# Experts' rows fetched by quarters of 128 columns and turned on VectorE

## The edit

From tile 2 on, the rows come as eight gathers of 128 rows by 128 columns: partition 32i + t of `xq[:, r, 4*half + n, :]` gets column quarter i of the row that stood at place 32n + t of that half. VectorE then turns blocks of 32x32 into `xt` in SBUF, four transposes of 256 columns per tile, and ScalarE and VectorE split `xt` as they did the PSUM banks. Chunk c of the contraction now holds columns 4p + c, so `e_w1` is loaded in that order and the two turns that stay on TensorE (tiles 0 and 1) read every fourth column. Gate and token have a table `meta_rows` and two gathers per tile. The quarter row numbers are made once, through a small table in DRAM.

```diff
-    x_rows = nc.dram_tensor("x_rows", (N + 1, ROWW), F32).ap()
+    x_rows = nc.dram_tensor("x_rows", (N + 1, DM), F32).ap()
+    x_quarters = x_rows.rearrange("n (a c) -> (n a) c", a=QUARTERS)
+    meta_rows = nc.dram_tensor("meta_rows", (N + 1, 2), F32).ap()
+    acc_rows = nc.dram_tensor("acc_rows", (P, EK), F32).ap()
...
-        ew1_v = e_w1.rearrange("e (c p) f -> e p c f", p=P)
+        ew1_v = e_w1.rearrange("e (p c) f -> e p c f", p=P)
... SyncE, after store_meta(B):
+            sp.wait_ge(rows_ready, 1)
+            sp.dma_start(acc_rows, acc[:, :]).then_inc(acc_out, 16)
+            sp.wait_ge(acc_out, 16)
+            for i in range(QUARTERS):
+                sp.dma_start(iq[Q * i:Q * (i + 1), :, :],
+                             acc_rows.rearrange("(g t) e -> t g e", t=Q)).then_inc(iq_in, 16)
... GpSimd:
+            def bring_meta(r, rows=N + 1):
+                for half in range(2):
+                    n = 2 * r + half
+                    pool.indirect_dma_start(
+                        out=xm[:, r, half, :], out_offset=None, in_=meta_rows[0:rows, :],
+                        in_offset=bass.IndirectOffsetOnAxis(ap=idx_c[:, n:n + 1], axis=0)).then_inc(
+                            meta_in[r], 16)
...
+            pool.tensor_scalar(iq[:, :, :], iq[:, :, :], float(QUARTERS), q_row[:, 0:1], ALU.mult,
+                               ALU.add).then_inc(iq_made, 1)
 
             def gather(t, r):
...
-                for half in range(2):
-                    n = 2 * r + half
-                    pool.wait_ge(rows_ready, 1)
-                    pool.wait_ge(idx_copied, t)
+                pool.tensor_copy(idx_c[:, 2 * r:2 * r + 2], acc[:, bass.ds(col, 2)])
+                pool.tensor_copy(idx_q[:, r, :, :], iq[:, :, bass.ds(col, 2)]).then_inc(idx_copied, 1)
+                pool.wait_ge(rows_ready, 1)
+                pool.wait_ge(idx_copied, t)
+                for g in range(W // Q):
+                    half, n = g // QUARTERS, g % QUARTERS
                     pool.indirect_dma_start(
-                        out=xg[:, n, :], out_offset=None, in_=x_rows,
-                        in_offset=bass.IndirectOffsetOnAxis(ap=idx_c[:, n:n + 1], axis=0)).then_inc(
-                            gathered[n], 16)
+                        out=xq[:, r, g, :], out_offset=None, in_=x_quarters,
+                        in_offset=bass.IndirectOffsetOnAxis(ap=idx_q[:, r, n, half:half + 1], axis=0)).then_inc(
+                            quarters_in[r], 16)
+                bring_meta(r)
... TensorE:
-            def turn_x(t, r, rounds):
+            def turn_x(t):
                 pe.wait_ge(ident_made, 1)
                 for half, bank in enumerate(xt_banks):
-                    pe.wait_ge(gathered[2 * r + half], 16 * rounds)
+                    pe.wait_ge(gathered[2 * t + half], 16)
+                    rows = xg[:, 2 * t + half, :].rearrange("p (k c) -> p c k", c=KC)
                     for n in range(KC):
-                        mm = pe.transpose(bank[:, n, :], xg[:, 2 * r + half, n * P:(n + 1) * P],
-                                          ident[:, :])
+                        mm = pe.transpose(bank[:, n, :], rows[:, n, :], ident[:, :])
                 mm.then_inc(xg_turned, 1)
...
             def step(t, r, s, more):
                 mul_h(t, runs)
-                if more:
-                    turn_x(t + 1, 1 - r, s + 1 + r)
                 mul_y(t, runs)
... ScalarE, in place of hi_xt from tile 2 on:
+            def hi_turned(t):
+                act.wait_ge(xg_turned, t + 1)
+                for n in range(2):
+                    act.activation(xth[:, 2 * n:2 * n + 2, :], xt[:, 2 * n:2 * n + 2, :],
+                                   ACT.Copy).then_inc(xth_ready, 1)
... VectorE:
+            def turn_rows(t, r, rounds):
+                rows = xq[:, r, :, :].rearrange("p g (k c) -> p c g k", c=KC)
+                dve.wait_ge(quarters_in[r], 16 * (W // Q) * rounds)
+                dve.wait_ge(xtl_ready, 2 * t)
+                for n in range(KC):
+                    ins = dve.transpose(xt[:, n, :].rearrange("p (g t) -> p g t", t=Q),
+                                        rows[:, n, :, :])
+                ins.then_inc(xg_turned, 1)
+            def lo_turned(t, r, rounds, stored):
+                for n in range(2):
+                    dve.wait_ge(xth_ready, 2 * t + n + 1)
+                    cs = slice(2 * n, 2 * n + 2)
+                    dve.tensor_tensor(xtl[:, cs, :], xt[:, cs, :], xth[:, cs, :].bitcast(F32),
+                                      ALU.subtract).then_inc(xtl_ready, 1)
+                take_meta(r, rounds + 1, stored)
...
             def step(t, r, s, more):
                 lo_ht(t)
                 if more:
+                    turn_rows(t + 1, 1 - r, s + r)
                     next_lo(t, r, s)
                 gate_y(t, r)
```

More of the change, by code:

```diff
@@ L66 @@
 HALF = N // 2
-ROWW = DM + 2
+QUARTERS = DM // P
 XW = DM + E
@@ L199, in build @@
         assert place["at"] <= 126 * KB, place["at"]
-        xg = at("xg", 0, [P, 4, ROWW], F32)
+        xg = at("xg", 0, [P, 4, DM], F32)
         e1h = at("e1h", 8 * KB + 256, [P, 2, KC, 512], F32R)
@@ L208, in build @@
         xtl = at("xtl", 80 * KB + Q, [P, KC, W], F32R)
+        xq = at("xq", 25 * KB, [P, 2, W // Q, P], F32)
+        xt = at("xt", 56 * KB, [P, KC, W], F32)
+        q_row = at("q_row", 33 * KB, [P, 1], F32)
+        idx_q = at("idx_q", 33 * KB + Q, [P, 2, QUARTERS, 2], U32)
+        iq = at("iq", 112 * KB, [P, QUARTERS, EK], F32)
         stage = at("stage", 131 * KB, [P, 4, 2048], F32)
@@ L226, in build @@
         num = small("num", [1, E])
+        xm = small("xm", [P, 2, 2, 2])
         assert place["at"] <= 112 * KB, place["at"]
@@ L347, in build @@
         xg_turned = sem("xg_turned")
+        acc_out = sem("acc_out")
+        iq_in = sem("iq_in")
+        iq_made = sem("iq_made")
+        quarters_in = [sem(f"quarters_in{n}") for n in range(2)]
+        meta_in = [sem(f"meta_in{n}") for n in range(2)]
         xth_ready = sem("xth_ready")
@@ L479, in _ @@
             sp.wait_ge(zero_made, 2)
-            sp.dma_start(x_rows[PAD_ROW:PAD_ROW + 1, 0:DM], pb[0][0:1, 0:DM]).then_inc(pad_stored, 16)
-            sp.dma_start(x_rows[PAD_ROW:PAD_ROW + 1, DM:DM + 2], meta[0:1, 0, :]).then_inc(pad_stored, 16)
+            sp.dma_start(x_rows[PAD_ROW:PAD_ROW + 1, :], pb[0][0:1, 0:DM]).then_inc(pad_stored, 16)
+            sp.dma_start(meta_rows[PAD_ROW:PAD_ROW + 1, :], meta[0:1, 0, :]).then_inc(pad_stored, 16)
             for m in range(2):
@@ L515, in store_meta @@
                 sp.wait_ge(gate_ready, b + 1)
-                dst = x_rows[MAIN * b:MAIN * (b + 1), DM:DM + 2].rearrange("(g r) c -> r g c", r=P)
+                dst = meta_rows[MAIN * b:MAIN * (b + 1), :].rearrange("(g r) c -> r g c", r=P)
                 sp.dma_start(dst, meta[:, :, :]).then_inc(meta_stored, 16)
@@ L534, in _ @@
                 sp.wait_ge(xr_ready, 2 * (t + 1))
-                sp.dma_start(x_rows[P * t:P * (t + 1), 0:DM], xr[:, g % 2, 0:DM]).then_inc(x_stored[g % 2], 16)
+                sp.dma_start(x_rows[P * t:P * (t + 1), :], xr[:, g % 2, 0:DM]).then_inc(x_stored[g % 2], 16)
                 if t + RING < NG:
@@ L676, in _ @@
                         gathered[n], 16)
+            bring_meta(0, MAIN * (B - 1))
             for half in range(2):
@@ L685, in _ @@
                         gathered[n], 16)
+            bring_meta(1)
+            pool.wait_ge(acc_added, STAGES)
+            for i in range(QUARTERS):
+                pool.memset(q_row[Q * i:Q * (i + 1), :], float(i)).then_inc(iq_made, 1)
+            pool.wait_ge(rows_ready, 1)
+            pool.wait_ge(iq_in, 16 * QUARTERS)
+            pool.wait_ge(iq_made, QUARTERS)
+            pool.tensor_scalar(iq[:, :, :], iq[:, :, :], float(QUARTERS), q_row[:, 0:1], ALU.mult,
+                               ALU.add).then_inc(iq_made, 1)
             def gather(t, r):
@@ L691, in gather @@
                 col = pool.value_load(col_i[0:1, bass.ds(t, 1)], min_val=0, max_val=EK - 2)
-                pool.tensor_copy(idx_c[:, 2 * r:2 * r + 2], acc[:, bass.ds(col, 2)]).then_inc(idx_copied, 1)
-                for half in range(2):
-                    n = 2 * r + half
-                    pool.wait_ge(rows_ready, 1)
-                    pool.wait_ge(idx_copied, t)
+                pool.wait_ge(iq_made, QUARTERS + 1)
+                pool.wait_ge(rows_ready, 1)
+                pool.tensor_copy(idx_c[:, 2 * r:2 * r + 2], acc[:, bass.ds(col, 2)])
+                pool.tensor_copy(idx_q[:, r, :, :], iq[:, :, bass.ds(col, 2)]).then_inc(idx_copied, 1)
+                pool.wait_ge(rows_ready, 1)
+                pool.wait_ge(idx_copied, t)
+                for g in range(W // Q):
+                    half, n = g // QUARTERS, g % QUARTERS
                     pool.indirect_dma_start(
-                        out=xg[:, n, :], out_offset=None, in_=x_rows,
```

(38 more changed lines are left out.)

## What the kernel has to compute

```python
N, D, E, F = 4608, 512, 8, 1024
logits = x @ w_gate + modality_bias[modality_id]
e_idx = np.argmax(logits, axis=1)
...                                       # gate_w: softmax value of the chosen expert
for e in range(E):
    mask = e_idx == e
    if not mask.any():
        continue
    h = np.maximum(x[mask] @ w1[e], 0.0)
    out[mask] = gate_w[mask, None] * (h @ w2[e])
```

## Baseline

| | |
|---|---|
| time, median of 3 runs | 1188.93 us (1187.56 to 1189.38) |
| profiled execution, its own time | 1191.04 us |
| its span in the trace | 1189.3 us |
| PE busy | 1154.7 us, 97% of the span |
| DVE busy | 641.3 us, 54% |
| ACT busy | 397.3 us, 33% |
| POOL busy | 404.3 us, 34% |
| granted TensorE clock, mean | 0.996 |
| software DMA queue (gathers, scatters) | 6400 packets, 20.50 MB |

### Profiler output for the unedited kernel

The page is one execution under the profiler, slowest core; times in us unless marked ns, Lnnn a source line. Parts: engine busy times, 40 slices in busy tenths (PEclk is TensorE's granted clock), DMA queues, the critical chain, the costliest instruction groups (busy, mean ns, idle before and its releaser), DMA issues.

```text
span 1189.3 us, 29760 instructions
## 1 busy us (share of the span) xinstructions
PE 1154.7 (97%) x12126; PEld 1083.7 (91%) x12127; DVE 641.3 (54%) x1228; ACT 397.3 (33%) x906; POOL 404.3 (34%) x385
## 2 busy tenths in 40 slices
PE   8899989999999999999999999999999999999996
PEld 7678879999999999999999999998998999899895
DVE  0799688898987974753444557622222252222222
ACT  1566455555555541333223224111111141111110
POOL 2355866777766645550000000211211212121111
PEclk9999999999999999999999999999999999999998
DMA  9755362644726414345555555241111101111111
GB/s 349 266 173 149 100 198 78 201 121 148 197 79 200 102 44 125 107 133 140 134 138 135 135 163 176 70 179 45 46 51 35 44 27 55 44 52 45 35 48 41
DMA packets 99890, 137.12 MB, mean 115 GB/s; under 512 B 16835, under 2 KB 66115, under 8 KB 99780
## 3 DMA queue, kind: packets, MB, share of 16 engines
q1 hardware_dynamic: 40340, 78.77, 22.4%
q10 hardware_dynamic: 53040, 36.29, 10.8%
q0 software_dynamic: 6400, 20.50, 5.4%
HBM read 92.99 MB, written 43.06 MB: 114 GB/s over the span
## 4 chain that ended last, share of the span: by engine, by line
PE 55%; DVE 0%; POOL 0%; issue 0%; DMA 0%; ACT 0%; ACTq 0%; POOLq 0%; DVEq 0%
PE ab L728 6%; PE x2p L727 6%; PE ab L727 6%; PE ab L729 6%; PE x2p L729 6%; PE x2p L728 6%; PE rt L728 6%; PE rt L727 6%; PE rt L729 6%; PE sct L916 1%; PE ab L907 0%; DMA out<-y_out,tok_c 0%; DVE gl L1537 0%; POOL gst L635 0%; DVE kb L1511 0%
## 5 line engine op out<-in xcount | busy, mean ns | idle before, releaser
L728 PE MATMUL ab<-xtl,e1h 128*128 128x256 f32 x608 | 170.7, 281 | 0.0
L727 PE MATMUL ab<-xth,e1h 128*128 128x256 f32 x608 | 169.6, 279 | 0.0
L729 PE MATMUL ab<-xth,e1l 128*128 128x256 f32 x608 | 169.3, 278 | 0.0
L1400 ACT ACTIVATE hth<-ab 128x512 fp32r<-128x512 f32 x76 | 45.4, 597 | 333.9 <-PE ab L729 316.7
L707 POOL DMA_INDIRECT out<-y_out,tok_c x38 | 38.4, 1010 | 319.6 <-DVE y_out L2019 319.0
L1998 DVE SCALAR_TENSOR_TENSOR htl<-ab,hth 128x512 fp32r<-128x512 f32 x76 | 52.4, 691 | 156.2 <-ACT hth L1400 151.6
L728 PEld LDWEIGHTS ab<-xtl,e1h 128*128 128x128 f32 x608 | 114.5, 188 | 0.7
L727 PEld LDWEIGHTS ab<-xth,e1h 128*128 128x128 f32 x608 | 114.1, 188 | 1.0 <-issue 0.4
L729 PEld LDWEIGHTS ab<-xth,e1l 128*128 128x128 f32 x608 | 114.3, 188 | 0.0
L1085 ACT ACTIVATE pb<-pb,rc 128x72 f32<-128x72 f32 x320 | 83.2, 347 | 58.9 <-DVE rc L1472 58.9
L727 PE MATMUL ab<-xh,wh 128*128 128x256 f32 x336 | 96.4, 287 | 4.2 <-DVE kb L1511 2.9
(11 more groups left out here) (229 smaller groups left out, 3346.5 us busy)
## 6 DMA issues: line engine op xcount, KB each, us to landing
gr<-g_rows SPq DMA_DIRECT2D x36, 512.0 KB, 4.4
kv<-in_v SPq DMA_DIRECT2D x24, 512.0 KB, 4.9
qt<-in_q ACTq DMA_DIRECT2D x38, 256.0 KB, 3.3
kv<-in_k SPq DMA_DIRECT2D x16, 576.0 KB, 5.4
g_rows<-gst ACTq DMA_DIRECT2D x72, 128.0 KB, 2.8
g_rows<-gst ACTq DMA_DIRECT2D x36, 256.0 KB, 3.3
x_rows<-xr SPq DMA_DIRECT2D x36, 256.0 KB, 4.1
stage<-in_moe_w SPq DMA_DIRECT2D x8, 1024.0 KB, 10.5
```

Of the source, the lines that this page charges most:

```text
L727: pe.matmul(outp, lh, rh, start=first, stop=False)
L728: pe.matmul(outp, lh, rl, start=False, stop=False)
L729: return pe.matmul(outp, ll, rh, start=False, stop=last)
L1400: act.activation(hth[:, 2 * n:2 * n + 2, :].rearrange("p f n -> p (f n)"), ab[n // 2][:, n % 2, :], ACT.Relu).then_inc(hth_ready, 1)
```

## Forecast, written ahead of the run

The prediction took TensorE to be the limit in the expert steps: 1188.9 us, less 18 turns of 0.87 us (15.7), plus 0.5 allowed, gives about 1173.7 us. Range: 1172.0 to 1178.0 us in 8 of 10 cases.

## Measured

Run time went down by 1.4%.

The changed kernel takes 1171.3 us (median of 5 runs, 1168.96 to 1173.84), the kernel before 1188.05 us (5 runs). The ratio is 0.9863, 95% interval 0.9851 to 0.9875, so 14.9 to 17.7 us less. The forecast was 1173.7 us with a range from 1172.0 us: right in direction, and 0.7 us outside the range. A second set of runs on another chip gave 1171.25 beside 1187.32 us (ratio 0.9864, 0.9844 to 0.9884).

A forecast was written before the change was run, and what follows sets the result against it.

The forecast's parts named there:

- the end of the sum: Whole kernel: 1188.9 us, less 15.7 for turns taken off TensorE, plus 0.5 allowed, makes about 1173.7 us.
- the tightest: Tile 2's gathers: indices go through DRAM, last quarter issued near 774 us, landing near 778, about when VectorE asks.
- The allowance of 0.5 us: Tiles 0 and 1: reordered reads of the two turns staying on TensorE were allowed 0.5 us in all.
- Added work off the path: VectorE, each tile: four transposes of about 0.35 us, 1.4 us in all, off TensorE's chain.
- The strongest way to the other side: GpSimd's twelve issues at 2.0 us plus copies make 25.2 us and set the period: about 1225 us; slower had 0.04.

The follow-up runs named there:

- the late load: The changed kernel with SyncE loading the quarter row numbers only after both gathers of tile 1 have landed; 1167.78 us beside 1187.71 us.

## Review

### Why the direction was right and the size was short

The step that failed is the end of the sum. The forecast added up TensorE's part and took the rest of the span as given, so the closing drain of GpSimd and a new wait for tile 1 stood in it at nothing. The drain turned out 3.4 us shorter (6.61 to 3.18 us), which took 2.8 us off the end, and the wait cost 1.2 us.

- **Main cause: TensorE's transposes between h and y.** A turn is the eight TensorE transposes of the next tile's rows that stood between the products of h and of y. The forecast said that 18 turns of 0.87 us, 15.7 us, lie on TensorE's unbroken chain. That was right. The step of a tile fell from 23.04 to 22.15 us, 0.89 us a turn, and from h of tile 1 to the last y_out (VectorE's last write of the result) it is 16.4 us less (415.3 to 398.9). With the turns alone taken out of the kernel before, so that it computes on stale rows, it took 1172.3 beside 1187.71 us, 15.4 us less; with unused turns put back into the changed kernel it took 1186.24 us beside the same 1187.71.
- **The missing term: GpSimd's closing drain.** DRAIN is the instruction with which each engine closes the program. In both kernels GpSimd's is over last, after the last landing. It took 6.61 us before and 3.18 us after, and from the last y_out to the end the trace has 10.1 and 7.3 us: 2.8 us less. That it follows the number of indirect DMAs is shown: with 80, 95 and 110 of them in the kernel before it took 6.609, 7.834 and 9.059 us, 81.7 ns for each, and with 122 of them 1.3 us. The change issues 236 and so passes the point from which the earlier ones no longer count; it gained 2.8 us by luck, not by design.
- **The other missing term: the wait for tile 1.** The forecast called tile 2 the tightest, since its indices go through DRAM. Tile 2 cost TensorE nothing (VectorE waited 0.81 us for it). It was tile 1: the four loads of the quarter row numbers run beside its gathers, which land in 5.2 us. TensorE waited 0.83 us, and h of tile 1 starts 25.03 us after h of tile 0 in place of 23.86, 1.2 us lost. With those loads held back until tile 1 was in, it was 23.94 us and the kernel took 1167.78 beside 1187.71 us.
- **The allowance of 0.5 us** for the reordered reads of the two turns that stay was too large: from the start of a turn to the next product it is 0.89 us in place of 0.79, so 0.2 us for both. Half of that is inside the 1.2 us, the other half ahead of tile 0.
- **The sum as it should have been:** -16.4 - 2.8 + 1.2 = -18.0 us by the traces, where the forecast had -15.2. The two groups of timed runs gave 16.8 us (14.9 to 17.7) and 16.1 us (13.8 to 18.5) less. Only the second interval holds 18.0; the first ends 0.3 us below it. Each trace is one execution, and the first 740 us, which the sum leaves out, scatter by some microseconds. The difference of 1.2 to 1.9 us is not explained further.
- **How far off, and what was luck.** The measured time is 2.4 us under the forecast. 0.9 us of that is the starting point: 1188.9 us was the median of three runs of the kernel before, and five runs gave 1188.05. The other 1.5 us is the gain, 16.8 us in place of 15.2. From a start of 1188.05 the same sum gives 1172.9 us. That it comes so near is in part luck, since the shorter end and the wait for tile 1 were both missing and have opposite signs.
- **The range was too narrow.** Its lower end stood 1.7 us under the centre, while the runs of the kernel before spread over 1.8 us in three and 6 us and more in groups of 17 and 23.
- **Added work off the path.** VectorE's four transposes were put at 1.4 us and took 2.16 us when nothing disturbed them, 0.54 us each. The estimate scaled the softmax's transposes (contiguous, 576 columns in 0.75 us) by columns; the new ones read every fourth column and are shorter, and no run tells these two apart. It did not matter: the low part of tile 2 was written by 781.2 us and of tile 3 by 802.5 us, 4 to 5 us before TensorE's h of the tile began. The Trainium skill, page "VectorE: DVE Perf Modes", section "The three transpose paths", says that VectorE transposes 32x32 blocks only; that agrees with this kernel, whose gathers have to place the rows' quarters so that blocks of 32 suffice.
- **The strongest way to the other side** was that issues of 2.0 us each would make GpSimd's twelve exceed the step. They cost 1.25 us each and with the copies take 16.0 us of 22.15. With seven more a tile GpSimd did set the step, 25.2 us, and the kernel took 1256.49 us. The forecast price for a step of 25.2 us, 1225 us, was 31 us too low, mainly since GpSimd then ends far behind: from h of the last tile to the end of the span it is 58.0 us in place of 29.7. Already with four more a tile, the step nearly unchanged, the end cost 9.1 us more (16.4 us from the last y_out on, in place of 7.3).

What stays open: what makes the drain stop counting. It still counted all of 110 issues in the kernel before and not all of 122, bunched or spread. In all three kernels with 122 the 114th issue comes late, by 2.6 us where the others had been issued early, which is the likely place. But the drains of 1.30, 1.67 and 1.72 us are 15 to 20 issues by the price, more than the nine from the 114th on. The later places in the changed kernel, 38 or 26 issues before its end, were not found.

### What to carry to other kernels

Work on a TensorE that never waits costs the time by which it delays the next product, here 0.89 us for eight transposes. Taking it out of each of 18 steps paid in full, since the engines that took it over kept within the step. Then look at both ends of the chain: what new small loads run beside the last transfer that the first step waits for, and which engine closes the program, since a DRAIN stands in no list of busy time and was 6.6 us here. An engine that issues in program order and is behind at the end holds up the final stores with prefetches that nobody will use, as the 9.1 us with four more gathers a tile show; issuing the stores first was not tried.

### What the runs showed of the hardware

GpSimd's closing DRAIN took 0.076 us and 81.7 ns for every indirect DMA that it had issued, measured with 80, 95 and 110 of them; the first 80 moved rows of 2 KB and the added ones 8-byte rows some 600 us before. With 122 it took 1.30, 1.67 and 1.72 us in three kernels, and with 236 it was 3.178 us in each of four profiles (the changed kernel twice, with unused turns put back, and with the late load). In the expert steps an indirect DMA of 128 rows costs GpSimd 1.25 us (0.94 busy and 0.30 between) for rows of 8 and of 512 bytes, and 1.27 to 1.33 us for rows of 2 KB. Of the early gathers of 8-byte rows, from 528 us on, most were busy for 0.94 to 0.95 us and some for 1.2 to 1.9 us.
